# A two-layer kernel on one NeuronCore: one of four Strassen-style outputs is summed in PSUM, with a new order of products and of transfers

## The chip, the cores and the metric

The kernel runs on one NeuronCore of a Trainium2 chip. The time is the device time of one execution in microseconds (us). TensorE (PE) multiplies, ScalarE (ACT) and VectorE (DVE) copy and do elementwise work, SyncE (SP) only issues DMA transfers, and GpSimd (POOL) does nothing that matters here. Each engine runs its own list of instructions in the order in which it was written, and waits at semaphores for the others.

## What is computed

The reference runs attention, then a first block of four matrix products (`a = x @ w1`, `b = x @ w2`, `h = a * b @ w3`, `h @ w_out`), then a second block:

```python
def _moe2_ref(x, w_in, w_out) -> np.ndarray:
    h = x @ w_in
    g = h - np.tanh(h)
    return (g @ w_out).astype(np.float32)
```

There are 4608 tokens (8 batches of 512 rows and 256 rows of states), x has 512 columns, w_in is 512 x 2048 and w_out 2048 x 512. The change touches the second block alone.

## The kernel before

**Precision.** Every float32 product is made of three passes over split operands (`PASSES`: high by high, high by low, low by high), so each operand has a high and a low part (`yc_hi`, `yc_lo` for x; `wi` and `wz` hold both parts of the weights; `gsp` both parts of g).

**Pairs and steps.** The 8 batches are worked in 4 pairs (i = 0 to 3). For a pair, h = x @ w_in is done in 8 steps (p = 0 to 7; n = 8i + p). A step makes a 2 x 2 block of h: two tiles of 512 tokens by two groups of 128 features, with seven products in place of eight (Strassen's scheme in Winograd's form). Each product is 6 matmuls of 512 columns, in line L351. Two PSUM banks take them: `acc` (bank 0) and `diff` (bank 1):

- bank 0: P1, then P6 and P7 and P4 on top of it. ScalarE copies the sum away after P1 (`copy_s1`, L1537) and after P6 (`copy_su2`, L1543). VectorE's `add_c22` (L1757) makes output C22 after P7, and ScalarE's `copy_c21` (L1549) makes C21 after P4.
- bank 1: P5, then P3 on top of it. ScalarE copies P5 away (`copy_s5`, L1531), and VectorE's `add_c12` (L1752) makes C12 after P3. Then P2 starts the bank anew, and VectorE's `add_c11` (L1764) adds the saved copy of P1 to it, which is C11.

The outputs of a step lie in `h`: slots 0 and 1 (C12, C22) are of the pair's first tile, slots 2 and 3 (C11, C21) of the second. P1 also waits for its weights (`wi_in`).

**g = h - tanh(h).** Each tile of a step goes through a chain of ScalarE and VectorE instructions of 1024 columns. For the first tile: `square1` (L1556), `far1` (L1562) and `tanh1` (L1572) on ScalarE, `poly1` (L1769), `near1` (L1774), `select1` (L1780) and `rest1` (L1788) on VectorE, then `high1` (L1596) on ScalarE and `low1` (L1811) on VectorE, which split g. The second tile has the same with a 2. A step's chain runs beside the next step's products.

**The second product.** In step p, PE also does pieces of g @ w_out for the first tile: `first(i, f)` is feature group f, 12 matmuls (L1981) in two halves of 6, and accumulates into banks 4 to 7. In step p it does the second half-pair of group 2p - 3 and then group 2p - 2. After the last step comes `phase`: group 13 of the first tile, groups 0 and 1 of the second tile into banks 0 and 1, groups 14 and 15 of the first tile, groups 0 and 1 into banks 2 and 3. Then the second tile's groups 2 to 15 run; of its last four groups, the columns for banks 1 and 0 come first, and those for banks 2 and 3 are put between the products of the next pair's step 0, to cover its waits. The first half of step 0 of pair 0 is covered by the last work of the block before (`finish`).

In `phase`, the second tile's group 0 waits for `low2(i, 0)` (L1821) on VectorE. That instruction stands in `last_chain`, the list of elementwise work behind the last step, after the first half of the last step's first-tile chain, which is cut in halves of 512 columns there.

**Transfers.** SP issues all loads in one list: `wz` (512 KB, a ring of 6, one for each feature group of g @ w_out), `wi` (1792 KB, a ring of 2, one for each step), and between two pairs the x of the next pair (`load_y`, four transfers of 512 KB). A load waits at SP until its buffer is free, and everything behind it in the list waits too. `store_first` (L1460, 1 MB) stores the first tile's output; it waits for copies by ScalarE and VectorE. At the end of the last pair the 256 rows of states are worked between the groups, from `st_wi` and `st_wz`.

## Time and profile before

| | us |
|---|---|
| median of 3 runs | 1230.58 (1228.0 to 1233.69) |
| the profiled execution | 1225.78 |
| its span, first to last instruction | 1223.9 |
| PE busy in the span | 1197.6 |
| DVE busy | 837.0 |
| ACT busy | 620.4 |

The rest of the profiled execution, 1225.78 - 1223.9 = 1.9 us, lies before the first and after the last instruction. A matmul of 512 columns is shown with some 390 ns, but the next starts some 227 ns behind it: they are pipelined, and PE counts as busy without a break. A row of the timeline such as "x18" merges 18 instructions. In the lists of waits the engine named last is the one whose instruction ended the idle time.

### The profile page before, as it was taken

The page shows a single profiled execution, that of the slowest core. Times are in us where ns is not written, and L with a number is a line of the kernel's source. Part 1 is how long each engine was busy: PE and PEld are TensorE (multiplying, and loading weights), DVE is VectorE, ACT ScalarE, POOL GpSimd, SP SyncE. Part 2 cuts the span into 40 slices and gives each one's busy share as a digit, 9 for nine tenths or more (in the row PEclk, how much of TensorE's full clock was granted, in tenths as well). Part 3 has the DMA queues.
Part 4 walks back from the last instruction along what each step waited for, and adds up shares of the span by engine and source line. Part 5 has one row for each costly group of instructions (what it writes and reads, how often), then busy time and mean ns, then how long its engine had stood idle before and what let it go on. Part 6 is the DMA issues. An engine that isn't in the chain of part 4 may idle for free. (4 is left out here: it accounts for less than half of the span.)

```text
span 1223.9 us, 16635 instructions
## 1 busy us (share of the span) xinstructions
PE 1197.6 (98%) x6436; PEld 966.6 (79%) x6436; DVE 837.0 (68%) x970; ACT 620.4 (51%) x861; POOL 0.7 (0%) x7
## 2 busy tenths in 40 slices
PE   9999999999999999899999999999999999999998
PEld 6789777777777777688878788877888787888887
DVE  5666656656666655688874788864888847889543
ACT  6663433444444434466643666644666436666431
POOL 0000000000000000000000000000000000000000
PEclk9999999999999999999999999999999999999999
DMA  9931323323233235465583655674555846555883
GB/s 374 397 142 52 139 86 138 117 91 130 103 112 113 112 149 213 161 225 189 190 319 123 244 201 189 240 273 149 208 197 197 298 141 218 212 193 198 330 293 121
DMA packets 54462, 231.77 MB, mean 189 GB/s; under 512 B 5104, under 2 KB 6640, under 8 KB 50416
## 3 DMA queue, kind: packets, MB, share of 16 engines
q1 hardware_dynamic: 53632, 229.79, 51.3%
q8 instruction: 52, 0.85, 0.3%
q10 hardware_dynamic: 752, 0.92, 0.2%
q14 instruction: 26, 0.21, 0.0%
HBM read 187.70 MB, written 42.99 MB: 188 GB/s over the span
## 5 line engine op out<-in xcount | busy, mean ns | idle before, releaser
L351 PE MATMUL bank<-yc_hi,wi 128*128 128x512 f32 x896 | 297.1, 391 | 13.5 <-ACT snap L1537 5.8
L1981 PE MATMUL wide<-wz,gsp 128*128 128x512 f32 x1152 | 287.2, 389 | 0.0
L1981 PEld LDWEIGHTS wide<-wz,gsp 128*128 128x128 f32 x1152 | 216.3, 188 | 45.1
L351 PEld LDWEIGHTS bank<-yc_hi,wi 128*128 128x128 f32 x896 | 168.3, 188 | 52.1 <-ACT snap L1537 7.5
L351 PE MATMUL bank<-yc_lo,wi 128*128 128x512 f32 x448 | 174.5, 389 | 0.0
L1981 PE MATMUL bank<-wz,gsp 128*128 128x512 f32 x384 | 97.0, 395 | 5.5 <-DMA wz<-wz_parts 5.5
L1292 PE MATMUL wide<-psp_hi,w_hi 128*128 128x512 f32 x256 | 101.5, 397 | 0.3 <-DVE psp_lo L1205 0.2
L1292 PE MATMUL wide<-psp_lo,w_hi 128*128 128x512 f32 x256 | 99.8, 390 | 0.0
L1292 PE MATMUL wide<-psp_hi,w_lo 128*128 128x512 f32 x256 | 99.7, 389 | 0.0
L351 PEld LDWEIGHTS bank<-yc_lo,wi 128*128 128x128 f32 x448 | 84.2, 188 | 17.1
L1556 ACT ACTIVATE q<-h 128x1024 f32<-128x1024 f32 x32 | 34.0, 1062 | 111.6 <-issue 89.4
L1981 PEld LDWEIGHTS bank<-wz,gsp 128*128 128x128 f32 x384 | 70.5, 188 | 23.9 <-issue 6.2
L1130 ACT ACTIVATE psp_hi<-pm 128x512 fp32r<-128x512 f32 x64 | 40.5, 632 | 75.8 <-DVE pm L1203 75.8
L1607 ACT ACTIVATE gsp<-g 128x1024 fp32r<-128x1024 f32 x32 | 33.9, 1060 | 82.5 <-PE wide L1981 82.5
L1205 DVE TENSOR_TENSOR psp_lo<-pm,psp_hi 128x512 fp32r<-128x512 f32 x64 | 44.3, 693 | 44.7 <-ACT psp_hi L1130 44.7
L1821 DVE TENSOR_TENSOR gsp<-g,gsp 128x1024 fp32r<-128x1024 f32 x32 | 39.1, 1223 | 40.7 <-ACT gsp L1607 40.7
L1292 PEld LDWEIGHTS wide<-psp_hi,w_hi 128*128 128x128 f32 x256 | 48.0, 188 | 22.9 <-issue 11.7
L1203 DVE TENSOR_TENSOR pm<-am,bank 128x512 f32<-128x512 f32 x32 | 22.0, 686 | 56.2 <-ACT am L1126 55.6
L1126 ACT ACTIVATE am<-bank 128x512 f32<-128x512 f32 x32 | 19.1, 598 | 73.3 <-PE bank L1318 73.3
L1292 PEld LDWEIGHTS wide<-psp_hi,w_lo 128*128 128x128 f32 x256 | 48.1, 188 | 10.2
L1292 PEld LDWEIGHTS wide<-psp_lo,w_hi 128*128 128x128 f32 x256 | 48.1, 188 | 9.4
L1752 DVE TENSOR_TENSOR h<-bank,snap 128x512 f32<-128x512 f32 x32 | 22.1, 691 | 44.2 <-PE bank L351 43.4
(157 smaller groups left out, 2167.8 us busy)
## 6 DMA issues: line engine op xcount, KB each, us to landing
wz<-wz_parts SPq DMA_DIRECT2D x128, 512.0 KB, 5.9
wi<-wi_parts SPq DMA_DIRECT2D x32, 1792.0 KB, 7.8
wi_parts<-part_sp SPq DMA_DIRECT2D x16, 1024.0 KB, 4.8
xT<-in_x_cols SPq DMA_DIRECT2D x8, 1024.0 KB, 9.0
xs<-in_x_rows SPq DMA_DIRECT2D x8, 1024.0 KB, 8.4
wz_parts<-zpart_sp SPq DMA_DIRECT2D x16, 512.0 KB, 2.9
y_dram<-ysb SPq DMA_DIRECT2D x8, 1024.0 KB, 3.9
st_wi<-wi_parts SPq DMA_DIRECT2D x8, 1024.0 KB, 5.5
```

The source lines that it names most:

```text
L351: mm = pe.matmul(to, wi[:, s, op - 1, k, :], (self.y_hi, self.y_lo)[t][:, at, k, :], start=start and k + m == 0, stop=k == 1 and m == LAST ...
L1126: act.activation(am[:, :], pair[0], ACT.Copy).then_inc(a_copied, 1)
L1130: act.activation(psp[0][:, f % 2, :], pm[:, :], ACT.Copy).then_inc(p_hi, 1)
L1203: dve.tensor_tensor(pm[:, :], am[:, :], pair[1], ALU.mult).then_inc(p_done, 1)
L1205: dve.tensor_tensor(psp[1][:, f % 2, :], pm[:, :], plain(psp[0][:, f % 2, :]), ALU.subtract).then_inc(p_lo, 1)
L1292: mm = pe.matmul(py[c], w34[s][:, f, c * P:(c + 1) * P], psp[t][:, f % 2, :], start=f + m == 0, stop=f == NF1 - 1 and m == LAST)
L1556: act.activation(q[:, 0, :, :], h[:, 0:2, :], ACT.Square, scale=ROOT).then_inc(q1_done, 1)
L1607: act.activation(gsp[:, g_slot(1, p), 0, :, :], g2[:, 2 * p:2 * p + 2, :], ACT.Copy).then_inc(g2_hi, 2)
L1752: dve.tensor_tensor(h[:, 0, :], diff, snap[:, 2, :], ALU.add).then_inc(second.c12_added, 1)
L1821: dve.tensor_tensor(gsp[:, slot, 1, :, :], g2[:, 2 * p:2 * p + 2, :], plain(gsp[:, slot, 0, :, :]), ALU.subtract).then_inc(g2_lo, 2)
L1981: mm = pe.matmul(to, gsp[:, slot, s, f % 2, j * P:(j + 1) * P], second.wz[m % WZ][:, u, :], start=f + m2 == 0, stop=f == NF2 - 1 and m2 == ...
```

## The change

The sum for C11 moves into PSUM. `copy_s1` no longer copies P1 to `snap`, but from bank 0 into bank 1, and P2 accumulates onto it there (`start` is now False); `copy_c11` on ScalarE then copies the finished C11 out of bank 1. `add_c11` on VectorE is gone. The last two slots of `h` become two buffers of their own (`h_odd`), used in turn by even and odd steps.

The order of products in a step was P5, P1, P6, P3, P7, P2, P4; it becomes P1, P2, P6, P5, P7, P3, P4 (in step 0 of pairs 1 to 3 P4 comes before P3). P5 starts bank 1 anew and now waits for `c11_copied`. ScalarE and VectorE are put in a matching order: `tanh1` and `square2` of a step move behind the next step's `copy_s1`, `add_c12` moves to the end of VectorE's step, and `copy_c21`, `square1` and `far1` now end ScalarE's step. On SP the x of the next pair is loaded behind the load with number 19 instead of before number 18, and the `wi` for the next pair's step 1 behind number 25; in the last part `st_wi` for the state rows comes before loads 22 to 25.

The diff, cut to its core:

```diff
     def p5(self, pe, i, p):
         n = NP * i + p
-        pe.wait_ge(self.wi_in[n % 2], 16 * (n // 2 + 1))
-
-        after(pe, self.c11_added, n)
+        pe.wait_ge(self.c11_copied, n + 1)
         self.product(pe, i, p, self.diff, S1, T1, True, self.p5_done)
...
     def p2(self, pe, i, p):
 
-        pe.wait_ge(self.c12_added, NP * i + p + 1)
-        self.product(pe, i, p, self.diff, A12, B21, True, self.p2_done)
+        pe.wait_ge(self.s1_done, NP * i + p + 1)
+        self.product(pe, i, p, self.diff, A12, B21, False, self.p2_done)
...
         def copy_s1(n):
             act.wait_ge(second.p1_done, n + 1)
 
-            after(act, second.c11_added, n)
-            act.activation(snap[:, 1, :], acc, ACT.Copy).then_inc(second.s1_done, 1)
+            after(act, second.c12_added, n)
+            if n > 0 and n % NP == 0:
+
+                act.wait_ge(o2_dve, n // NP)
+            act.activation(diff, acc, ACT.Copy).then_inc(second.s1_done, 1)
+
+        def copy_c11(n):
+            act.wait_ge(second.p2_done, n + 1)
+
+            after(act, g2_done, n - 1)
+            act.activation(ho[n % 2][:, 0, :], diff, ACT.Copy).then_inc(second.c11_copied, 1)
```

ScalarE's step and what follows the last one:

```diff
         def step(i, p):
             n = NP * i + p
+            copy_s1(n)
+            tanh1(n - 1)
+            square2(n - 1)
+            copy_c11(n)
             far2(n - 1)
-            if p == 1:
-                copy_s1(n)
-                copy_s5(n)
-            else:
-                copy_s5(n)
-                copy_s1(n)
+            copy_su2(n)
             high1(n - 1)
             tanh2(n - 1)
-            copy_su2(n)
+            copy_s5(n)
             if p == NP - 1:
                 high2(i, 0)
+            copy_c21(n)
             square1(n)
             far1(n)
-            tanh1(n)
-            copy_c21(n)
-            square2(n)
 
         def last_chain(i):
             n = NP * i + NP - 1
+            tanh1(n)
+            square2(n)
             far2(n)
```

VectorE's step:

```diff
             low1(n - 1)
-            add_c12(n)
             near2(n - 1)
             add_c22(n)
             select2(n - 1)
             rest2(n - 1)
-            add_c11(n)
+            add_c12(n)
```

TensorE's first step of a pair (`column` is a part of the pair before's last groups) and its other steps:

```diff
         def first_step(i):
-            opening(i)
+            if i > 0:
+                pe.wait_ge(o2_act, 3 * i - 2)
+            second.p1(pe, i, 0)
             if i == 0:
                 finish(pe, range(2))
             else:
                 column(i - 1, 2, TAIL)
+            second.p2(pe, i, 0)
             second.p6(pe, i, 0)
...
+            second.p5(pe, i, 0)
+            second.p7(pe, i, 0)
+            if i > 0:
                 column(i - 1, 3, TAIL[2:])
-            second.p4(pe, i, 0)
-            second.p2(pe, i, 0)
+                second.p4(pe, i, 0)
+                second.p3(pe, i, 0)
+            else:
+                second.p3(pe, i, 0)
+                second.p4(pe, i, 0)
...
         def step(i, p):
-            if p == 1:
-                second.p1(pe, i, p)
-                second.p5(pe, i, p)
-            else:
-                second.p5(pe, i, p)
-                second.p1(pe, i, p)
+            second.p1(pe, i, p)
+            if p > 1:
                 first(i, 2 * p - 3, 0)
+            second.p2(pe, i, p)
             second.p6(pe, i, p)
-            second.p3(pe, i, p)
             if p > 1:
                 first(i, 2 * p - 3, 1)
+            second.p5(pe, i, p)
             second.p7(pe, i, p)
-            second.p2(pe, i, p)
             first(i, 2 * p - 2, 0)
+            second.p3(pe, i, p)
             second.p4(pe, i, p)
             first(i, 2 * p - 2, 1)
```

SP's list, between two pairs and in the last part:

```diff
                 load_wz(at + 2 * p + 3)
-                if n + 2 < NP * PAIRS:
+                if last and p >= NP - 2:
+                    load_states_wi(p - NP + 2)
+                elif p < NP - 1:
                     second.load_wi(sp, n + 2)
-                else:
-                    load_states_wi(n + 2 - NP * PAIRS)
-                if p == NP - 1 and not last:
-                    second.load_y(sp, i + 1)
                 load_wz(at + 2 * p + 4)
...
                 load_wz(at + 19)
+                second.load_y(sp, i + 1)
                 store_first(i)
-                for r in range(20, 2 * NF2 + 3):
+                for r in range(20, 26):
+                    load_wz(at + r)
+                second.load_wi(sp, n + 2)
+                for r in range(26, 2 * NF2 + 3):
                     load_wz(at + r)
...
-        for r in range(20, 26):
+        for r in range(20, 22):
             load_wz(at + r)
-        load_states_wi(2)
-        load_wz(at + 26)
-        load_states_wi(3)
-        load_wz(at + 27)
-        load_states_wi(4)
+        for s in range(2, 5):
+            load_states_wi(s)
+            load_wz(at + 20 + s)
```

**ScalarE at the end of pair 0**, from the last step's `copy_su2` on (bank0 and bank1 are `acc` and `diff`, wide0 is the buffer of tanh, h2_107 and h2_1_109 the outputs of the step). Before:

```order
L1543 ACTIVATE snap_108<-bank0 128x512 [waits c12_added,p6_done]
L1607 ACTIVATE gsp_111<-g2_110 128x1024 [waits l4_first,g2_done]
L1556 ACTIVATE q2_106<-h2_107 128x1024 [waits g1_done,c22_added,c12_added]
L1562 ACTIVATE far_109<-q2_106,cut_99 128x1024 [waits q1_done]
L1572 ACTIVATE wide0<-h2_107 128x1024 [waits sel2_done,c22_added,c12_added]
L1549 ACTIVATE h2_107<-bank0 128x512 [waits g2_done,p4_done]
L1579 ACTIVATE q2_106<-h2_107 128x1024 [waits g2_done,c21_copied,c11_added]
```

Now:

```order
L1534 ACTIVATE snap_110<-bank1 128x512 [waits c22_added,p5_done]
L1619 ACTIVATE gsp_113<-g2_112 128x1024 [waits l4_first,g2_done]
L1561 ACTIVATE h2_1_109<-bank0 128x512 [waits g2_done,p4_done]
L1568 ACTIVATE q2_106<-h2_107 128x1024 [waits g1_done,c22_added,c12_added]
L1574 ACTIVATE far_111<-q2_106,cut_99 128x1024 [waits q1_done]
L1584 ACTIVATE wide0<-h2_107 128x1024 [waits sel2_done,c22_added,c12_added]
L1591 ACTIVATE q2_106<-h2_1_109 128x1024 [waits g2_done,c21_copied,c11_copied]
```

`square1`, `far1` and `tanh1` stood ahead of the copy of bank 0 after P4; now they stand behind it, and `c12_added` comes after P3.

**TensorE in step 1 of pair 1**, the first matmul of each product and of the first piece of g @ w_out (bank0 is `acc`, bank1 is `diff`; wide1 holds banks 4 and 5). Before:

```order
L351 MATMUL bank0<-yc_hi_104,wi1_114 128x512 [waits c21_copied,wi_in1]
...
L351 MATMUL bank1<-yc_hi_104,wi1_114 128x512 [waits c11_added,wi_in1]
...
L351 MATMUL bank0<-yc_hi_104,wi1_114 128x512 [waits s1_done2]
...
L351 MATMUL bank1<-yc_hi_104,wi1_114 128x512 [waits s5_done]
...
L351 MATMUL bank0<-yc_hi_104,wi1_114 128x512 [waits su2_done]
...
L351 MATMUL bank1<-yc_hi_104,wi1_114 128x512 [waits c12_added]
...
L1981 MATMUL wide1<-wz2_117,gsp_111 128x512 [waits o1_act,o1_dve,wz_in2,g1_lo]
```

Now:

```order
L352 MATMUL bank0<-yc_hi_104,wi1_116 128x512 [waits c21_copied,wi_in1]
...
L352 MATMUL bank1<-yc_hi_104,wi1_116 128x512 [waits s1_done2]
...
L352 MATMUL bank0<-yc_hi_104,wi1_116 128x512 [waits s1_done2]
...
L352 MATMUL bank1<-yc_hi_104,wi1_116 128x512 [waits c11_copied]
...
L352 MATMUL bank0<-yc_hi_104,wi1_116 128x512 [waits su2_done]
...
L1984 MATMUL wide1<-wz2_119,gsp_113 128x512 [waits o1_act,o1_dve,wz_in2,g1_lo]
```

P1 (bank 0) is followed at once by P2 (bank 1), which waits for the copy of P1; five products stand ahead of the first piece of g @ w_out where six stood.

## Rows read from the trace of the kernel before

**Rows 1.** The page's first part: busy time, share of the span and instructions.

```profile
PE 1197.6 (98%) x6436; PEld 966.6 (79%) x6436; DVE 837.0 (68%) x970; ACT 620.4 (51%) x861; POOL 0.7 (0%) x7
```

**Rows 2.** Who waited for whom, PE: total us, times, longest.

```profile
PE bank L351 <- ACT snap L1537: 5.8, 4, 2.2
PE bank L351 <- ACT snap L1543: 5.7, 4, 1.6
PE bank L1981 <- DMA wz<-wz_parts: 5.5, 4, 1.9
PE bank L351 <- DVE h L1757: 2.0, 1, 2.0
...
PE wide L2069 <- DMA st_wi<-wi_parts: 1.0, 1, 1.0
```

**Rows 3.** Two stretches: busy time by engine, granted PE clock, DMA share, GB/s.

```profile
500.00:520.00 20.00, 14.87 (x63) 11.36 (x62) 13.46 (x15) 10.62 (x14) 0.00 (x0) 1.00 0.45 165
740.00:760.00 20.00, 20.00 (x90) 16.59 (x89) 17.33 (x16) 13.03 (x16) 0.00 (x0) 1.00 0.65 244
```

**Rows 4.** Timeline of a middle step, pair 1: start, duration, engine, line, operation.

```profile
721.63 0.39 PE L351 MATMUL bank<-yc_hi,wi 128*128 128x512 f32 x1
...
721.90 1.22 DVE L1769 SCALAR_TENSOR_TENSOR q<-q 128x1024 f32<-128x1024 f32 x1
...
722.06 0.60 ACT L1549 ACTIVATE h<-bank 128x512 f32<-128x512 f32 x1
...
722.74 1.06 ACT L1579 ACTIVATE q<-h 128x1024 f32<-128x1024 f32 x1
...
723.22 1.23 DVE L1774 SCALAR_TENSOR_TENSOR q<-q,h 128x1024 f32<-128x1024 f32 x1
...
723.83 1.15 ACT L1583 ACTIVATE far<-q,cut 128x1024 uint8<-128x1024 f32 x1
...
724.54 1.31 DVE L1780 COPY_PREDICATED q<-far,wide 128x1024 f32<-128x1024 uint8 x1
...
725.94 1.23 DVE L1788 TENSOR_TENSOR g<-h,q 128x1024 f32<-128x1024 f32 x1
...
727.25 1.07 ACT L1596 ACTIVATE gsp<-g 128x1024 fp32r<-128x1024 f32 x1 [0.52 <-DVE g L1788]
...
728.42 1.22 DVE L1811 TENSOR_TENSOR gsp<-g,gsp 128x1024 fp32r<-128x1024 f32 x1
```

**Rows 5.** Timeline where pair 1 begins, steps 0 and 1; idle before in brackets.

```profile
676.49 0.60 ACT L1549 ACTIVATE h<-bank 128x512 f32<-128x512 f32 x1 [0.40 <-PE bank L351]
...
676.98 1.14 ACT L1562 ACTIVATE far<-q,cut 128x1024 uint8<-128x1024 f32 x1
...
685.71 0.58 ACT L1543 ACTIVATE snap<-bank 128x512 f32<-128x512 f32 x1
...
686.34 0.50 PE L351 MATMUL bank<-yc_hi,wi 128*128 128x512 f32 x1 [1.56 <-ACT snap L1543]
686.39 0.69 DVE L1752 TENSOR_TENSOR h<-bank,snap 128x512 f32<-128x512 f32 x1 [0.20 <-ACT snap L1543]
```

**Rows 6.** Timeline where pair 0 ends.

```profile
612.34 4.24 PE L1981 MATMUL wide<-wz,gsp 128*128 128x512 f32 x18
612.38 0.68 DVE L1769 SCALAR_TENSOR_TENSOR q<-q 128x512 f32<-128x512 f32 x1
...
615.20 1.22 DVE L1821 TENSOR_TENSOR gsp<-g,gsp 128x1024 fp32r<-128x1024 f32 x1
...
616.48 3.02 PE L1981 MATMUL bank<-wz,gsp 128*128 128x512 f32 x12
```

**Rows 7.** Timeline behind it: the store, and PE's wait for a load.

```profile
628.73 0.34 SPq L1460 DMA_DIRECT2D out<-ysb  x1
...
635.19 1.62 PE L1981 MATMUL bank<-wz,gsp 128*128 128x512 f32 x6 [1.90 <-DMA wz<-wz_parts]
```

More of the change, by code:

```diff
@@ L300, in load_y @@
         after(sp, self.p4_done, NP * i)
-        after(sp, self.p2_done, NP * i)
+        after(sp, self.p3_done, NP * i)
         sp.wait_ge(self.y_out, 16 * (2 * i + 2))
@@ L1371, in stage_moe2 @@
     ob, h, q, far, snap, turn = second.ob, second.h, second.q, second.far, second.snap, second.turn
-    g1, g2, gsp = second.g1, second.g2, second.gsp
+    g1, g2, gsp, ho = second.g1, second.g2, second.gsp, second.h_odd
     k = 1024
@@ L1445, in load_states_wi @@
                 sp.wait_ge(second.p4_done, NP * PAIRS - 1 + s)
-                sp.wait_ge(second.p2_done, NP * PAIRS - 1 + s)
+                sp.wait_ge(second.p3_done, NP * PAIRS - 1 + s)
             else:
@@ L1497, in sync @@
         store_first(PAIRS - 1)
-        for r in range(20, 26):
+        for r in range(20, 22):
             load_wz(at + r)
-        load_states_wi(2)
-        load_wz(at + 26)
-        load_states_wi(3)
-        load_wz(at + 27)
-        load_states_wi(4)
-        load_wz(at + 28)
-        for s in range(3):
-            load_states_wz(s + 2)
-            load_states_wi(s + 5)
-            load_wz(at + 29 + s)
-        for s in range(5, NP):
-            load_states_wz(s)
+        for s in range(2, 5):
+            load_states_wi(s)
+            load_wz(at + 20 + s)
+        for s in range(5, NP):
+            load_states_wz(s - 3)
+            load_states_wi(s)
+            load_wz(at + 20 + s)
+        load_states_wz(5)
+        load_wz(at + 28)
+        load_wz(at + 29)
+        load_states_wz(6)
+        load_wz(at + 30)
+        load_wz(at + 31)
+        load_states_wz(7)
         sp.wait_ge(o2_act, 3 * PAIRS - 2)
@@ L1546, in copy_c21 @@
             act.wait_ge(second.p4_done, n + 1)
-            after(act, g2_done, n)
-            act.activation(h[:, 3, :], acc, ACT.Copy).then_inc(second.c21_copied, 1)
+            after(act, g2_done, n - 1)
+            act.activation(ho[n % 2][:, 1, :], acc, ACT.Copy).then_inc(second.c21_copied, 1)
         def square1(n):
@@ L1555, in square1 @@
             after(act, g1_done, 2 * n)
-            act.activation(q[:, 0, :, :], h[:, 0:2, :], ACT.Square, scale=ROOT).then_inc(q1_done, 1)
+            act.activation(q[:, 0, :, :], h[:, :, :], ACT.Square, scale=ROOT).then_inc(q1_done, 1)
         def far1(n):
@@ L1571, in tanh1 @@
                 after(act, o2_act, 3 * (n // NP))
-            act.activation(turn[:, :], h[:, 0:2, :].rearrange("p f s -> p (f s)"), ACT.Tanh).then_inc(tanh1_done, 1)
+            act.activation(turn[:, :], h[:, :, :].rearrange("p f s -> p (f s)"), ACT.Tanh).then_inc(tanh1_done, 1)
         def square2(n):
-            act.wait_ge(second.c11_added, n + 1)
+            act.wait_ge(second.c11_copied, n + 1)
             act.wait_ge(second.c21_copied, n + 1)
             after(act, g2_done, n)
-            act.activation(q[:, 1, :, :], h[:, 2:4, :], ACT.Square, scale=ROOT).then_inc(q2_done, 1)
+            act.activation(q[:, 1, :, :], ho[n % 2][:, :, :], ACT.Square, scale=ROOT).then_inc(q2_done, 1)
         def far2(n):
@@ L1633, in first_step @@
                 empty_second(i - 1, 2)
+            copy_c11(n)
             copy_su2(n)
-            square1(n)
+            copy_s5(n)
             if i > 0:
@@ L1751, in add_c12 @@
             dve.wait_ge(second.su2_done, n + 1)
+            after(dve, g1_done, 2 * n)
             dve.tensor_tensor(h[:, 0, :], diff, snap[:, 2, :], ALU.add).then_inc(second.c12_added, 1)
@@ L1757, in add_c22 @@
             dve.tensor_tensor(h[:, 1, :], acc, snap[:, 0, :], ALU.add).then_inc(second.c22_added, 1)
-        def add_c11(n):
-            dve.wait_ge(second.p2_done, n + 1)
-            dve.wait_ge(second.s1_done, n + 1)
-            after(dve, g2_done, n)
-            dve.tensor_tensor(h[:, 2, :], diff, snap[:, 1, :], ALU.add).then_inc(second.c11_added, 1)
         def poly1(n, fs):
@@ L1795, in near2 @@
             dve.wait_ge(u2_done, n + 1)
-            dve.scalar_tensor_tensor(q[:, 1, :, :], q[:, 1, :, :], 1.0, h[:, 2:4, :], ALU.add, ALU.mult).then_inc(near2_done, 1)
+            dve.scalar_tensor_tensor(q[:, 1, :, :], q[:, 1, :, :], 1.0, ho[n % 2][:, :, :], ALU.add, ALU.mult).then_inc(near2_done, 1)
         def select2(n):
@@ L1854, in step @@
             low1(n - 1)
-            add_c12(n)
             near2(n - 1)
@@ L1859, in step @@
             rest2(n - 1)
-            add_c11(n)
+            add_c12(n)
         def last_chain(i):
@@ L1975, in block @@
                     elif j == 1:
-                        pe.wait_ge(second.c11_added, NP * (i + 1))
+                        pe.wait_ge(second.c12_added, NP * (i + 1))
                     else:
@@ L2002, in tensor, with first_step @@
         TAIL = range(NF2 - 4, NF2)
-        def opening(i):
-            if i > 0:
-                pe.wait_ge(o2_dve, i)
-            second.p5(pe, i, 0)
+        def first_step(i):
             if i > 0:
@@ L2017, in first_step @@
                 column(i - 1, 2, TAIL)
+            second.p2(pe, i, 0)
             second.p6(pe, i, 0)
-            second.p3(pe, i, 0)
-            if i > 0:
-                column(i - 1, 3, TAIL[:2])
-            second.p7(pe, i, 0)
             if i == 0:
```

27 lines of the change are left out of this document (14 added, 13 removed).

## The prediction

> **What bounds the kernel now.** I read the page's first part first: TensorE is busy for 1197.6 of the span's 1223.9 us, VectorE and ScalarE for 68% and 51% [rows 1]. So time can only come from the 26 us in which TensorE sits idle, or be lost where TensorE begins to wait. The list of who waited for whom says where the second block's share lies: 5.8 + 5.7 us ahead of products for ScalarE's copies and 2.0 for VectorE, 13.5 us in nine waits; 5.5 us ahead of g  w_out for a weight load; and 1.0 us for `st_wi` in the last part [rows 2]. The nine waits all lie in steps 0 and 1 of the four pairs. A middle step has none: 20.00 of 20 us busy, against 14.87 where pair 0 begins [rows 3]. The reader is to see that the middle steps give nothing and can lose, and that each pair has a start and an end where the elementwise chain sets the pace.
>
> **The tools of the sum.** All gaps are start to start. A matmul slot is (4.24 - 0.39) / 17 = 0.2265 us [rows 6], a product six of them, 1.36 us. From the start of a product's last matmul to ScalarE's copy of it is 722.06 - 721.63 = 0.43; VectorE is taken alike. Square to far 1.09, poly to near 1.32, near to select 1.32, select to rest 1.40, rest to high 1.31, high to low 1.17 [rows 4] (two are the second tile's instructions, of the same shapes). A copy to the next, independent ScalarE instruction is 676.98 - 676.49 = 0.49, some 0.1 less than its duration [rows 5]. From ScalarE to VectorE is 0.10 (685.71 + 0.58 to 686.39), to PE 0.05, so far to poly is 1.15 + 0.10 = 1.25. A matmul that waited shows 0.50 in place of 0.39 [rows 5]: each wait of PE costs 0.11 more.
>
> **1. The end of a pair, four times.** Before, `square1` and `far1` of the last step ran ahead of `copy_c21`, and VectorE began the halved chain at 612.38, just as the last product ended; its low part ended at 616.42 and PE began at 616.48, where the slot was 612.34 + 18 x 0.2265 = 616.42 [rows 6]. Its 12 matmuls took 3.02 where 2.88 are due, so this place cost 0.20. Now the chain begins with `copy_c21` of the last product: 0.43 + 0.49 + 1.09 + 1.25, then four halved instructions, 615.20 - 612.38 = 2.82, and 1.22 for the low part [rows 6], then 0.05 + 0.11: 7.46 us from P4's last matmul. PE has 18 matmuls to cover it: 19 x 0.2265 = 4.30. The wait is 3.16, the loss 2.96 a pair, **+11.8**. What comes behind (groups 14 and 15, the store) hangs on the same VectorE list and moves with it.
>
> **2. The start of a pair.** Before: 13.5 + 9 x 0.11 = 14.5 us [rows 2, 5]. Now, pairs 1 to 3: (a) P1 of step 0 comes right behind the matmuls that fill bank 0, whose copy P5 used to cover: 0.43 + 0.60 + 0.05 + 0.11 - 0.23 = 0.96. (b) In step 1, P2 stands directly behind P1, and `copy_s1` stands behind `square1` and `far1`, which wait for `add_c12` after P3: 0.43 + 0.69 + 0.08 + 1.09 + 1.05 + 0.60 + 0.05 + 0.11 = 4.10, less 7 slots, 2.51. (c) Group 0 then waits for `low1`: 0.43 + 0.69 + 0.08 + 1.09 + 1.25 + 1.32 + 1.32 + 1.40 + 1.31 + 1.17 + 1.22 + 0.05 + 0.11 = 11.44, less 31 slots and (b), 9.53: 1.91. Sum 5.38. In pair 0 (a) is P1 of step 1 behind P4 (0.96), and two copies for the block before (0.49 each) stand between `copy_c21` and `square1`: (b) 4.80 - 2.55 = 2.25, (c) 12.14 - 10.23 = 1.91, sum 5.12. Together 3 x 5.38 + 5.12 = 21.3: **+6.8**.
>
> **3. The middle steps, 24 of them (p = 2 to 7).** VectorE loses an add of 0.69, ScalarE gains a copy of 0.60; neither is full, VectorE with 17.33 of 20 us before [rows 3]. But group 2p - 2 waits for `low1`, and its chain again starts at P4 of the step before: 0.43 + 0.49 + 1.09 + 1.25 + 1.32 + 1.32 + 1.40 + 1.31 + 1.17 + 1.22 + 0.05 + 0.11 = 11.16 [rows 4, 5], against 49 slots, 11.10. That is 0.06 a step, **+1.4**. It is a race within the rounding of its rows: if `square1` follows the copy after 0.68, as it did when it depended on it [rows 4], it is 0.25 a step and 6.0 in all; if 0.06 shorter, nothing. I take 0.49, since here they are independent.
>
> **4. The copy of P1 into bank 1.** No row shows ScalarE reading one bank and writing another. It is bounded by 0.58 to 0.60 (the copies to `snap`) and by 1.06, a whole instruction of 1024 columns. I take 0.60, the same shape. In the middle steps six matmuls cover it with some 0.3 us to spare. At 1.06 it would cost 0.46 at (b) four times and some 0.2 in each middle step, 6 us. Below 0.58 would give back a tenth of a microsecond. The Trainium skill ("ScalarE: Activation LUTs", "Step-by-step: what each stage is for") notes that ScalarE reaches PSUM faster than SBUF, which speaks for the low end; by it (b) would be shorter by some hundredths, and no row here shows a copy from bank to bank.
>
> **5. The transfers.** The wait of 1.90 us at the second tile's group 4 [rows 7] is for a load that SP issues behind the store, and the store waits for VectorE's last copies. Neither moved against the other, so the 5.5 us stay; the queue was empty of x by then, before as now. x itself is issued some 4 us later, and its first use is VectorE's own list, behind the chain of part 1. `wi` for step 1 goes behind load 25; step 1 is 40 us off. In the last part `st_wi` goes ahead of four loads of 512 KB, which are not needed for over 8 us, so the wait of 1.0 goes: **-1.1**. If the store should get through sooner, up to -5.9 more.
>
> **Sum:** 11.8 + 6.8 + 1.4 - 1.1 = +18.9. On the profiled execution, 1225.8 + 18.9 = 1244.7; that one is 4.8 us under the median of 1230.6, inside the runs' spread, so on the median it is **1249.5 us**, 1.5% slower.
>
> **Rivals.**
> *The middle steps bind.* Part 3's other end, or part 4's: +4.6 to +6, 1254 to 1256. For it: every link of the chain is in a row, and there is no slack. Against it: only one link would have to differ, and the row for the independent case says 0.49. 15%.
> *The transfers pay back.* The new order also takes the 5.5 us: 1249.5 - 5.9 = 1243.6. Against it: the load stands behind the store as before [rows 7]. 8%.
> *Even.* The end of the pair is covered after all (-11.8) and the loads too: 1232. It would need the last step's far flags before P4 has ended, which ScalarE's list forbids. 3%.
> *Faster.* The point of a PSUM sum is that bank 1 is free earlier and no add stands in the chain; if the waits at the pairs' starts went and the end were covered, 14.5 + 1.1 would be saved: 1215. It decides at the end of the pair: from where P4's last matmul starts, g's low part must be there within 4.30 us, and I count 7.46. 4%.
> *The clock.* The granted clock was 1.00 with 5.1 us of idle in 20 [rows 3], and the longest wait was 2.2. Waits of 3.2 are new. If the clock fell to 1.2 GHz for the 12 matmuls behind each, 12 x 0.2265 = 2.7 us each, 1249.5 + 10.9 = 1260. The Trainium skill ("TensorE: Matmul & The Clock Gate", "HAM oscillation — how this bites in real kernels") says that repeated idle of TensorE brings the half clock back; by this rule the new waits would be paid twice. The trace shows no such fall. 3%.
> My forecast has the rest, 67%.
>
> **The numbers.** A change of 0.5%, 6 us, is about what a measurement of this kernel can tell from none. Slower by more than that: forecast, middle steps, transfers, clock, 93%; within it 3%; faster 4%. The range takes the forecast, the transfers' end and the middle steps' end with the runs' spread: 1241 to 1257, which leaves out the last three rivals and a little of the others.
>
> **What would show it.** In the profile after: PE idle of some 3 us, four times, ahead of line L1984's bank matmuls, released by VectorE's `gsp` at L1826; at each pair's start a wait near 2.4 for `copy_s1` (L1543) and near 1.9 for `low1` (L1816); in the middle steps next to no idle (0.2 us a step would mean part 3's other end); the copy bank<-bank near 0.60; no wait for `st_wi`; 1.9 us for `wz` as before. If PE began group 0 of the second tile without a wait, the first step of the sum would be wrong, and with it the sign.

## The result and the profile after

The changed kernel takes 1252.54 us (median of 4 runs, 1251.73 to 1253.67). The kernel before, beside it, takes 1229.29 (4 runs, 1226.67 to 1233.69). The ratio is 1.0186, with a 95% interval of 1.0154 to 1.0219: 23 us slower. The forecast was 1249.5, between 1241 and 1257, so the sign and the range held. The profiled execution took 1251.73 us (span 1249.9) against 1225.78 (span 1223.9), 26 us more.

The first part of the page, to be held against [rows 1]:

```profile
PE 1207.9 (97%) x6436; PEld 968.9 (78%) x6436; DVE 813.4 (65%) x938; ACT 630.2 (50%) x893; POOL 0.7 (0%) x7
```

The edit did what it says: VectorE has 32 instructions and 23.6 us less, ScalarE 32 more and 9.8 us more. But TensorE's idle time grew from 26.3 to 42.0 us. With the same 6436 matmuls, its busy time grew too, by 10.3 us. Who waited for whom (total us, times, longest), to be held against [rows 2]:

```profile
PE bank L1984 <- DVE gsp L1826: 11.3, 4, 2.8
PE bank L352 <- ACT bank L1543: 8.4, 4, 2.2
PE wide L1984 <- DVE gsp L1816: 6.9, 6, 1.7
PE bank L1984 <- DMA wz<-wz_parts: 5.8, 3, 1.9
PE bank L352 <- ACT ysb L1636: 2.1, 3, 0.7
...
PE bank L352 <- ACT h L1561: 0.8, 1, 0.8
```

The first row is the new wait at the end of a pair. The second, third, fifth and sixth are the starts; the third also holds two short waits (0.15 and 0.19 us) in middle steps. The wz waits stayed (5.5 before) and the one for `st_wi` is gone. The timeline at the end of pair 0 (start, duration, engine, line), to be held against [rows 6]:

```profile
612.38 0.68 DVE L1764 TENSOR_TENSOR h<-bank,snap 128x512 f32<-128x512 f32 x1
612.54 4.24 PE L1984 MATMUL wide<-wz,gsp 128*128 128x512 f32 x18
612.74 0.60 ACT L1561 ACTIVATE h<-bank 128x512 f32<-128x512 f32 x1 [3.44 <-PE bank L352]
613.23 1.05 ACT L1568 ACTIVATE q<-h 128x1024 f32<-128x1024 f32 x1
...
615.50 0.69 DVE L1774 SCALAR_TENSOR_TENSOR q<-q 128x512 f32<-128x512 f32 x1 [2.44 <-ACT far L1574]
...
618.33 1.22 DVE L1826 TENSOR_TENSOR gsp<-g,gsp 128x1024 fp32r<-128x1024 f32 x1
...
619.60 1.19 PE L1984 MATMUL bank<-wz,gsp 128*128 128x512 f32 x4 [2.82 <-DVE gsp L1826]
```

The halved chain used to begin on VectorE at 612.38. Now it begins at 615.50, because `square1` starts only at 613.23. Two things hold it back, and they end almost together. It stands behind the copy of P4's output (L1561), and it needs C12, whose add (L1764) now ends VectorE's step and is done at 612.38 + 0.68 = 613.06. So `square1` ahead of the copy, and nothing else changed, could start no more than 0.17 us earlier. The distance from the end of the C12 add to `square1` is 0.13 to 0.17 us at every pair's end and in every middle step of this trace. TensorE has its 18 matmuls as cover and then waits.

The start of pair 1, from the timeline: first P1 of step 0, then P2 of step 1, then group 0.

```profile
668.23 0.50 PE L352 MATMUL bank<-yc_hi,wi 128*128 128x512 f32 x1 [0.69 <-ACT ysb L1636]
...
687.02 0.50 PE L352 MATMUL bank<-yc_hi,wi 128*128 128x512 f32 x1 [2.18 <-ACT bank L1543]
...
694.40 0.96 PE L1984 MATMUL wide<-wz,gsp 128*128 128x512 f32 x3 [1.65 <-DVE gsp L1816]
```

The added copy, from the view of line L1543 (min, median and max in ns):

```profile
L1543 ACT ACTIVATE bank<-bank x32: 577/582/582, 495.4 to 1132.0; 128x512 f32<-128x512 f32 x32
```

So bank to bank costs no more than bank to SBUF: 581 ns in the mean, against 581 to 598 for the four copies of the same shape to SBUF (lines L1534, L1555, L1549 and L1561). Middle steps (p = 2 to 7), from the timeline: the same group, one step apart.

```profile
537.20 1.52 PE L1984 MATMUL wide<-wz,gsp 128*128 128x512 f32 x6
...
552.25 1.52 PE L1984 MATMUL wide<-wz,gsp 128*128 128x512 f32 x6
...
740.00 1.66 PE L1984 MATMUL wide<-wz,gsp 128*128 128x512 f32 x6 [0.19 <-DVE gsp L1816]
```

A step takes 15.05 us. Its 66 matmuls would take 66 x 0.2265 = 14.95. In two of the steps 0.15 to 0.19 of wait shows on top. The kernel before takes 14.96 in each of its middle steps.

What the waits don't explain is the busy time. Stretches of 2 us (busy time by engine, granted clock, DMA share, GB/s):

```profile
638.00:640.00 2.00, 1.68 (x4) 1.42 (x5) 2.00 (x2) 1.46 (x2) 0.00 (x0) 0.59 1.03 422
640.00:642.00 2.00, 2.00 (x6) 1.54 (x6) 1.90 (x3) 0.00 (x0) 0.00 (x0) 0.56 1.03 424
...
972.00:974.00 2.00, 1.05 (x3) 0.85 (x4) 1.97 (x3) 0.43 (x1) 0.00 (x0) 0.72 0.96 352
974.00:976.00 2.00, 2.00 (x6) 1.61 (x5) 1.97 (x4) 0.98 (x1) 0.00 (x0) 0.50 0.93 252
```

Most of the other 3.5 us of busy time are matmuls that start late with too little idle before them to show, in the middle steps above all (24 x 0.1). The profiled execution of before has no fall. Other executions of that kernel have them: the mean granted clock was 1.000 for 1226.0 us, 0.997 to 0.999 for 1227.6 to 1229.6, and 0.992 to 0.996 for 1230.4 to 1232.8. The changed kernel's four runs had 0.990 to 0.994. The spread of the kernel before, 7 us, is mostly its clock.

### The profile page after: what moved, and what is told of

The parts are those of the page before. It is cut to its first block, busy times and chain, and to the rows that moved or that the text cites. A ratio compares the mean times of both kernels' runs of the same rounds, so it can differ in the third digit from the quotient of the medians.

```text
span 1249.9 us, 16601 instructions
## 1 busy us (share of the span) xinstructions
PE 1207.9 (97%) x6436; PEld 968.9 (78%) x6436; DVE 813.4 (65%) x938; ACT 630.2 (50%) x893; POOL 0.7 (0%) x7
## 4 chain that ended last, share of the span: by engine, by line
PE 87%; DVE 5%; ACT 3%; DMA 2%; issue 2%; SPq 0%; DVEq 0%; ACTq 0%
PE bank L352 21%; PE wide L1984 18%; PE wide L1291 14%; PE bank L1984 7%; PE wide L1317 7%; PE bank L1317 7%; PE bank L929 3%; PE wide L957 2%; PE wide L2067 2%; PE wide L2081 2%; DMA wz<-wz_parts 1%; PE bank L103 1%; PE wide L103 1%; ACT far L1574 1%; DVE q L1785 1%
## 5 line engine op out<-in xcount | busy, mean ns | idle before, releaser
L1984 PE MATMUL wide<-wz,gsp 128*128 128x512 f32 x1152 | 291.8, 393 | 6.9 <-DVE gsp L1816 6.9
L1984 PE MATMUL bank<-wz,gsp 128*128 128x512 f32 x384 | 101.5, 408 | 17.1 <-DVE gsp L1826 11.3
L1984 PEld LDWEIGHTS bank<-wz,gsp 128*128 128x128 f32 x384 | 73.3, 195 | 36.5 <-DVE gsp L1826 14.8
L1774 DVE SCALAR_TENSOR_TENSOR q<-q 128x1024 f32<-128x1024 f32 (+1 forms) x36 | 39.8, 1106 | 81.2 <-ACT far L1574 81.2
L1561 ACT ACTIVATE h<-bank 128x512 f32<-128x512 f32 x32 | 19.1, 598 | 124.3 <-PE bank L352 124.3
```

Source lines behind the costliest of these rows:

```text
L1774: dve.scalar_tensor_tensor(q[:, 0, fs, :], q[:, 0, fs, :], KAPPA, q[:, 0, fs, :], ALU.add, ALU.mult).then_inc(u1_done, fs.stop - fs.start)
L1984: mm = pe.matmul(to, gsp[:, slot, s, f % 2, j * P:(j + 1) * P], second.wz[m % WZ][:, u, :], start=f + m2 == 0, stop=f == NF2 - 1 and m2 == ...
```

## The experiments

**The transfers alone** (x1_transfers): the kernel before with only SP's new order.

```
-                for r in range(20, 2 * NF2 + 3):
+                second.load_y(sp, i + 1)
+                store_first(i)
+                for r in range(20, 26):
+                    load_wz(at + r)
+                second.load_wi(sp, n + 2)
...
+        for s in range(2, 5):
+            load_states_wi(s)
+            load_wz(at + 20 + s)
```

> The kernel before with the changed kernel's order of transfers and nothing else. Theory: the transfers have next to no part in the loss. The wait of 1.0 us for st_wi at the start of the last part goes, and the three waits of 1.8 to 1.9 us for a wz load (5.5 us) stay, since that load still stands behind the store: 1.1 us less than the kernel before, a ratio of 0.999. Rival 1: the new order pays back the wz waits as well: 6.6 us less, ratio 0.995. Rival 2: wi or x now come late somewhere, and part of the 26 us is theirs: ratio above 1.002, with a new wait of TensorE for wi or of ScalarE for x.

1228.92 us (10 runs, 1226.92 to 1232.71), ratio to before 1.0002 (0.9989 to 1.0015). TensorE's waits:

```profile
PE bank L351 <- ACT snap L1541: 5.8, 4, 2.2
PE bank L1985 <- DMA wz<-wz_parts: 5.8, 3, 1.9
PE bank L351 <- ACT snap L1547: 4.7, 3, 1.6
PE bank L351 <- DVE h L1761: 2.0, 1, 2.0
```

The `st_wi` wait is gone and the wz waits stayed, as the theory says. The gain of 1.1 us is below what the times can show. The transfers have no part in the loss that the times can show. This trace also shows the clock's falls in the kernel before's own waits, one behind the first wait of step 1 in pair 0 and three behind the wz waits:

```profile
514.00:516.00 2.00, 2.00 (x7) 1.59 (x7) 2.00 (x2) 0.95 (x2) 0.00 (x0) 0.70 0.90 231
516.00:518.00 2.00, 2.00 (x6) 1.52 (x6) 1.57 (x2) 1.79 (x3) 0.00 (x0) 0.50 1.05 436
...
638.00:640.00 2.00, 2.00 (x6) 1.62 (x5) 1.90 (x3) 0.00 (x0) 0.00 (x0) 0.50 1.04 426
```

**The last step in the old order** (x5_last_old): the changed kernel, where in step 7 alone three things go back at once: P3 comes early, VectorE's add for C12 stands first, and `square1` no longer stands behind the copy.

```
+            if p == NP - 1:
+                copy_s5(n)
+                high1(n - 1)
+                tanh2(n - 1)
+                high2(i, 0)
+                square1(n)
+                far1(n)
+                tanh1(n)
+                copy_c21(n)
+                return
...
+            if p == NP - 1:
+                second.p5(pe, i, p)
+                first(i, 2 * p - 3, 1)
+                second.p3(pe, i, p)
+                second.p7(pe, i, p)
...
```

> The changed kernel, with the last step of each pair in an order like the one before: P3 ahead of P7 and P4, ScalarE's square, far and tanh of the even half ahead of the copy of P4's output, VectorE's C12 add first in the step; the PSUM sum and all else stay. Theory: the wait at a pair's end is a matter of where the even half's chain begins, and not of the PSUM sum. The four waits of 2.8 us fall to about 1.0 us (4.1 in all), a new wait of 0.65 us for C22's copy appears in each last step: 8 us less than the changed kernel by the idle alone, ratio to it 0.993, to the kernel before 1.012. Rival 1: the waits were also what lowered TensorE's clock there, so 1.7 us more come back: 10 us less. Rival 2: the wait does not hang on that chain (VectorE's low part is late for another reason): four waits of 2.8 us stay, time as the changed kernel's.

1240.23 us (1238.99 to 1240.41), ratio to before 1.0084 (1.0068 to 1.0101): 12.3 less than the changed kernel.

```profile
PE bank L1998 <- DMA wz<-wz_parts: 5.7, 3, 1.9
PE bank L1998 <- DVE gsp L1833: 2.9, 4, 0.7
PE wide L1998 <- DVE gsp L1823: 2.7, 6, 1.6
```

The waits at the pair's end went from 11.3 to 2.9 us, so the place is right, and so is the theory: the wait hangs on where the first tile's chain begins in the last step. It is no property of the PSUM sum. Which of the three moves did it the run does not tell. By the row of C12's add above, the copy's place alone would have given next to nothing. The new wait of 0.65 us that I had expected does not show. Five falls of the clock stand in this trace, but three of them (510, 858, 1032 us) lie between the wait for P1's copy and the wait for `low1` behind it, and that one shrank from 1.65 to some 0.23 us in those pairs. Such a fall costs 1.7 - 1.4 = 0.3 us. With its falls taken off in this way the span is 1238.4 - 5 x 1.7 + 3 x 1.4 = 1234.1, against 1243.1 for the changed kernel. So the waits are worth 9.0 of the 12.3 us, and some 3 are clock. I had expected 8 to 10.

**The wait filled with matmuls** (x6_dummies): 12 matmuls that nobody reads, in the wait at the end of pairs 0 to 2.

```
+            if i < PAIRS - 1:
+                pe.wait_ge(second.c12_added, NP * (i + 1))
+                for _ in range(12):
+                    pe.matmul(bank[1], second.y_hi[:, B11, 0, 0:P], second.y_hi[:, B11, 1, :], start=True, stop=True)
```

> The changed kernel, with 12 matmuls into bank 1 whose result nobody reads, at the end of pairs 0 to 2, in the place where TensorE waits 2.8 us for VectorE's low part. They wait only for the add that empties bank 1, so they should fill the wait and delay nothing: by the chain the end stays where it was, TensorE's idle falls by 8 us and its busy time grows by 8. Theory: the falls of the granted clock hang on idle of TensorE just ahead of them. Then the stretch at half clock at 972 to 976 us goes and with it 1.7 us, while those behind the three wz waits stay (3 x 1.7 us): 1.7 us less than the changed kernel. Rival 1: all four falls hang on idle summed over more of the program, so that all go: 6.8 us less. Rival 2: the falls have nothing to do with the pair's end: same time within 0.5 us, and the falls at the same places.

1246.72 us (1246.35 to 1247.87), ratio 1.0142 (1.0126 to 1.0157): 5.8 less than the changed kernel, with 36 matmuls more. The mean granted clock was 0.996 to 0.999.

```profile
PE bank L352 <- ACT bank L1543: 8.4, 4, 2.2
PE wide L1984 <- DVE gsp L1816: 6.7, 5, 1.7
PE bank L1984 <- DMA wz<-wz_parts: 5.8, 3, 1.9
PE bank L1984 <- DVE gsp L1826: 2.8, 1, 2.8
```

The other waits are as they were, and the trace holds one fall in place of four: span 1245.0 less 1.7 is 1243.3, against 1249.9 less 6.8 = 1243.1. Without its falls the changed kernel takes the same time with these matmuls as without them, so all of the gain is clock. It is nearer to the first rival than to my theory. Whether a fall hangs on more than the wait just ahead of it this does not show. The same three wz waits of 1.9 us brought three falls in the changed kernel's trace and one here, but they also brought three in x1_transfers, where no wait stands at the pair's end, and the two waits of 1.9 us for loads in the trace of the kernel before brought none.

**The order without the PSUM sum** (x7c): P1 goes to SBUF as before, and VectorE adds.

```
-            act.activation(diff, acc, ACT.Copy).then_inc(second.s1_done, 1)
+            act.activation(snap[:, 1, :], acc, ACT.Copy).then_inc(second.s1_done, 1)
...
-        self.product(pe, i, p, self.diff, A12, B21, False, self.p2_done)
+        self.product(pe, i, p, self.diff, A12, B21, True, self.p2_done)
...
+            dve.tensor_tensor(ho[n % 2][:, 0, :], diff, snap[:, 1, :], ALU.add).then_inc(second.c11_copied, 1)
```

> The changed kernel without the PSUM sum: ScalarE copies P1 to SBUF as before, P2 starts its own sum in bank 1, and VectorE adds the two between select and rest of the step before; new order of products and of transfers as in the changed kernel. Theory: the new order alone carries the loss, and the PSUM sum takes part of it back, since without it an add of 0.69 us stands in VectorE's chain ahead of the low part for which TensorE waits in every step: 12 us more than the changed kernel (1264.5, ratio to it 1.010), of which about 1.7 us a pair in the middle steps and 2 us where step 1 waits. Rival 1: the PSUM sum costs more than it saves (its copy and wait of 1.0 us in the chain of P2): time under the changed kernel's. Rival 2: the add hides beside other work: same time within 1 us.

1265.40 us (1264.60 to 1266.98), ratio 1.0294 (1.0278 to 1.0309): 12.9 more than the changed kernel, where 12 was expected, at about the same clock (0.989 to 0.991).

```profile
PE bank L1986 <- DVE gsp L1826: 11.3, 4, 2.8
PE bank L352 <- DVE h L1769: 9.9, 4, 2.5
PE wide L1986 <- DVE gsp L1816: 6.6, 27, 0.6
...
549.42 1.65 PE L1986 MATMUL wide<-wz,gsp 128*128 128x512 f32 x6 [0.18 <-DVE gsp L1816]
```

Every middle step now waits, and takes 15.45 us in place of 15.05, which makes 24 x 0.4 = 9.6 of the 12.9. So the loss belongs to the new order of products and of the lists that go with it, and in that order the PSUM sum is worth 13 us against an add at this place, between select and rest. What the add costs at another place in VectorE's list is not measured. The PSUM sum can't be tried in the old order, where P5 and P3 use bank 1 between P1 and P2.

**How much slack the middle steps have** (x9_double_c21): the copy of P4's output done twice in steps 2 to 6.

```
+            if 2 <= n % NP < NP - 1:
+                act.activation(snap[:, 1, :], acc, ACT.Copy)
```

> The changed kernel with ScalarE's copy of P4's output done twice in the steps 2 to 6 of each pair, 20 times in all (the first one's result is read by nobody). Theory: the chain copy, square, far, poly, near, select, rest, high, low binds each middle step; the half of a copy that a next ScalarE instruction waits for, 0.49 us, shows in full less what slack there is: the period of a middle step grows from 15.05 to 15.48 or so, a wait for low1's part in front of line L1984 shows in each, and the whole is 8.7 us longer than the changed kernel. Rival 1: the middle steps are bound by TensorE alone, and the 0.1 us that a step is longer than before comes from elsewhere: no change. Rival 2: only the overlap counts: 20 x 0.58 = 11.6 us.

1265.84 us (1261.11 to 1266.26), 13.3 more than the changed kernel. The profiled executions, whose clocks are alike (0.992 and 0.994), differ by 9.3. One step from the timeline:

```profile
537.37 1.52 PE L1986 MATMUL wide<-wz,gsp 128*128 128x512 f32 x6
...
552.91 1.30 PE L1986 MATMUL wide<-wz,gsp 128*128 128x512 f32 x5
```

15.54 us in place of 15.05: the whole 0.49 by which a copy holds up the next ScalarE instruction shows in each step, 20 x 0.49 = 9.8. The chain binds the middle steps with no slack at all; the rest of the median's growth is clock (0.985 to 0.992).

**The load ahead of the store** (x3_after_wz20 on the changed kernel, x2_before_wz20 on x1_transfers):

```
+                load_wz(at + 20)
                 store_first(i)
-                for r in range(20, 26):
+                for r in range(21, 26):
```

> The changed kernel with one load of wz (the 21st of a pair) issued ahead of the store of the first tile instead of behind it; slots and semaphores stay. Theory: the three waits of 1.92 us are TensorE waiting for that load because the store ahead of it in the queue waits for VectorE: they go, 5.8 us and 3 x 0.11 for the matmuls that waited, and the falls of the clock behind them go too: 6 to 11 us less than the changed kernel. Rival 1: the waits go but the falls of the clock move to the waits that are left (pair's end, step 1): 6 us less, mean granted clock still under 0.994. Rival 2: the load is bound by its slot (the matmuls that read it before), not by the store: waits stay.

1245.40 us (1243.78 to 1246.11), 7.1 less than the changed kernel. The wz waits are gone, 3 x (1.93 + 0.27) = 6.6 (the 0.27 is worked out in the next section). The falls are not: the mean granted clock is 0.990 to 0.993, and in the trace they now stand at all four pair ends and at two waits of step 1, for example

```profile
968.00:970.00 2.00, 1.80 (x4) 1.49 (x5) 1.93 (x4) 0.00 (x0) 0.00 (x0) 0.50 1.05 307
1142.00:1144.00 2.00, 1.39 (x3) 1.17 (x4) 1.93 (x4) 0.08 (x1) 0.00 (x0) 0.50 0.97 322
```

That is rival 1.

> The kernel before with the new order of transfers and the 21st load of wz ahead of the store, so that of its waits only those in steps 0 and 1 of a pair are left. Theory: 1.1 us for st_wi and 5.8 us for wz come off, 7 us less than the kernel before by the waits alone, ratio 0.994, and the falls of the clock, where some are left, lie at the starts of pairs. Rival 1: the clock falls hang on idle in sum, so they go altogether, and the executions agree within 1 us at 1217: ratio 0.991. Rival 2: another load comes late instead: ratio 0.999.

1221.23 us (1218.93 to 1222.24), ratio to before 0.9931 (0.9908 to 0.9953), clock 0.997 to 0.999. The theory said 0.994; the first rival's 0.991 lies at the interval's edge, but its steady executions at 1217 did not come.

**Load and filled wait together** (x16_dummies_wz20):

> The changed kernel with the load ahead of the store and with the 12 unread matmuls in the wait at the end of pairs 0 to 2. Theory: a fall of the clock needs more idle than one wait of 2 us gives; with the waits at the pairs' ends filled and the wz waits gone, those left are 0.7, 2.2 and 1.7 us within 30 us at each pair's start and 2.8 at the end of pair 3. x6_dummies without the wz waits: 1246.7 - 5.8 - 0.3 = 1240.6 and a mean granted clock of 0.998 or more. Rival: the clock falls behind any wait near 2 us, in some executions and not in others; then the waits of step 1 take over, clock 0.993 to 0.996, 1242 to 1244.

1239.68 us (1238.53 to 1241.49), ratio 1.0082 (1.0065 to 1.0099), clock 0.996 to 0.997. With this run the two causes stand in a square:

| | pair ends unfilled | filled |
|---|---|---|
| wz waits there | 1252.5, clock 0.990 to 0.994 | 1246.7, 0.996 to 0.999 |
| wz waits gone | 1245.4, 0.990 to 0.993 | 1239.7, 0.996 to 0.997 |

The load is worth 7.1 and 7.0 and does not lift the clock. The filled waits are worth 5.8 and 5.7 and lift it. So in the changed kernel most of what costs clock hangs on the waits of 2.8 us. (x5_last_old cut the same waits to 0.7 us and its mean clock stayed at 0.991 to 0.994, but three of the five falls in its trace stand where they cost little.) The time came near the theory's 1240.6; the clock came as the rival has it. The theory behind it, that one wait of 2 us is not enough for a fall, did not hold. One of the two falls in this trace stands behind the wait of 2.18 us in step 1 of pair 1, and in x1_transfers three falls stand behind waits of 1.9 us with no other wait in the 100 us ahead of them.

**Both repairs** (x15_after_both: x5_last_old and the load):

> The changed kernel with both repairs, the old order of the last step (x5_last_old) and the load ahead of the store (x3_after_wz20). Theory: the two add up. By the waits alone x5_last_old took off 9 us and x3_after_wz20 6: 1252.5 - 15 = 1237, less 1 to 3 us of clock: 1235, a ratio to the kernel before of 1.005. Rival 1: the clock comes back in full with so few long waits left: 1230, 1.000. Rival 2: the falls of the clock move to the 2.2 us waits of step 1 and cost in full: 1238, 1.007.

1230.92 us (10 runs, 1230.39 to 1231.16), ratio 1.0012 (1.0003 to 1.0022): the time of rival 1, though not its full clock. Of the 23 us all but some 1.7 are back, with the PSUM sum in place, but part of that is the load, which x2_before_wz20 shows to be worth as much without it. Against the old kernel with the same load, 1221.23 us, the new scheme is still 10 us behind. The ten executions lie within 0.8 us although their clocks go from 0.994 to 0.999. The trace shows a reason. Behind the wait for P1's copy the clock falls, and the group behind it, which waits 1.64 us where pair 1 begins, here, in pair 2, finds `low1` done:

```profile
852.35 0.50 PE L352 MATMUL bank<-yc_hi,wi 128*128 128x512 f32 x1 [2.18 <-ACT bank L1544]
...
859.73 1.66 PE L1999 MATMUL wide<-wz,gsp 128*128 128x512 f32 x6
...
854.00:856.00 2.00, 2.00 (x6) 1.57 (x5) 1.82 (x3) 1.78 (x3) 0.00 (x0) 0.50 1.00 406
```

**The old sums with better order** (x13_starts, x14_more): x2_before_wz20 with ScalarE's list of step 1 in a new order, and then, in x14_more, two moves more.

```
+            if p == 1:
+                copy_s1(n)
+                far2(n - 1)
+                copy_s5(n)
+                copy_su2(n)
+                high1(n - 1)
+                tanh2(n - 1)
...
+            if p == 1:
+                first(i, 0)
+                second.p2(pe, i, p)
+                second.p4(pe, i, p)
+                return
...
             add_c12(n)
+            add_c22(n)
             if i == 0:
                 after_first(dve)
-            add_c22(n)
```

> The kernel of x2_before_wz20 with a new order of ScalarE's work in step 1 of each pair alone: the copy of P1 ahead of far2, the copies of P5 and of P6 ahead of high1 and tanh2. No sum in PSUM, the products in the order before. Theory: of the 13.5 us of waits in steps 0 and 1 most hang on the order of ScalarE's list, not on bank 1's being emptied by a copy: 3.4 us less than x2_before_wz20 by the chain, 10 us less than the kernel before, ratio 0.991, and with so little idle left no fall of the clock: executions within 1.5 us of each other. Rival 1: far2 comes later and VectorE's select of the odd half with it, which shows as a wait for bank 1 behind it: no gain over x2. Rival 2: the clock falls as before: spread of 6 us and a median 2 to 3 us above.

1216.47 us (1214.70 to 1220.14), ratio 0.9899 (0.9871 to 0.9926): the gain came as expected (4.8 us under x2_before_wz20, where 3.4 was expected), the steadiness did not, with clocks from 0.995 to 1.000. TensorE's waits:

```profile
PE bank L351 <- DVE h L1761: 7.6, 4, 2.4
PE bank L351 <- DVE h L1766: 2.0, 1, 2.0
```

> The kernel of x13_starts with two further changes of order: in step 1 of each pair g @ w_out's group 0 stands whole ahead of P2 and P4, and in step 0 VectorE's add for C22 stands ahead of its copies for the block before. Theory: the waits of 1.7 us for C12's add in step 1 stay as they are in cause, but group 0's second half stands ahead of them as cover, 0.3 us a pair, and the 1.98 us wait of P4 in pair 0 falls by the copies' part, some 0.9 us: 2 us less than x13_starts, 1214.5, ratio to the kernel before 0.988. Rival 1: nothing is gained, since the waits hang on VectorE's list and only move to the next product: 1216.5, 0.990. Rival 2: the copies for the block before come late for its last transfer and x: slower than x13_starts.

1211.63 us (1211.46 to 1212.05), ratio 0.9857 (0.9843 to 0.9872): the fastest version, 17.6 us under the kernel before and 40.9 under the changed one. I had expected 1214.5. The waits:

```profile
PE wide L1990 <- DVE gsp L1820: 4.1, 4, 1.2
PE wide L876 <- POOL ident L633: 1.5, 1, 1.5
...
PE bank L351 <- ACT snap L1542: 1.0, 1, 1.0
```

Against x13_starts the waits in the second block fell from 9.5 to 5.1 us, more than the 2 expected, and the clock stayed at 1.000 in all four executions. No wait is longer than 1.5 us here.

## Why the prediction was right, point by point

**How the working compares.** Take the falls off each profiled execution: 1249.9 - 6.8 = 1243.1 against 1223.9, +19.2 us. The sum said +18.9. It is that close by luck in part: in it the starts were 1.6 too dear and the middle steps 1.7 too cheap, and the two cancel. The forecast time is close by luck too. The medians lie 23.2 us apart, 4.3 more than the sum; the times differ by only 3, since the median of before was 1230.6 over the three runs of that time and is 1229.3 over four.

**The cost of a wait.** The prediction charged a wait of before with its shown idle and 0.11. But the idle is counted from the end of the last matmul, 0.39 after its start, where a slot is 0.2265. So a wait delays TensorE by the shown figure plus 0.16 plus 0.11 = 0.27. Before, nine waits in the starts make 13.5 + 9 x 0.27 = 15.9 us and not 14.5. That is the step that failed in part 2; what the prediction worked in slots, the kernel after, came out right.

**1. The pair's end.** Shown 2.82; in slots, 619.60 - (612.54 + 18 x 0.2265) + 0.11 = 3.09 a pair, where 3.16 stood. Less the 0.20 of before, 4 x 2.89 = +11.6 (11.8 predicted). x5_last_old shows that the late start of the chain is the cause. The prediction began that chain with `copy_c21` alone. It did end last, but C12's add ended within 0.17 us of it, and that second path the prediction did not price.

**2. The starts.** For pairs 1 to 3: 0.69, 2.18 and 1.65 shown, with 0.27 each 0.96, 2.45 and 1.92 (0.96, 2.51 and 1.91 predicted). Pair 0, first wait for line L1561: 1.05, 2.14 and 1.93, together 5.12 (5.12 predicted). In all 3 x 5.33 + 5.12 = 21.1, less 15.9: +5.2 and not +6.8, by the step above.

**3. The middle steps.** 15.05 - 14.95 = 0.10 a step (0.06 predicted), 2.4 in all, and 0.7 more in the two steps that show a wait (their periods are some 0.35 longer): +3.1 and not +1.4. The choice of 0.49 for the copy was right, and x9_double_c21 measured it. That the steps have no slack was right too. With 3.1 / 24 = 0.13 a step the outcome lies between the forecast and the rival's 0.25.

**4. The copy bank to bank.** 0.58, against 0.60 taken: 581 ns in the mean here, and 581 for the copy to `snap` in line L1534 of the same kernel. The Trainium skill ("ScalarE: Activation LUTs", "Step-by-step: what each stage is for") has ScalarE faster to PSUM than to SBUF. These two lines do not show it; the other three copies to SBUF took 588 to 598 ns, so the most it can be worth here is 17 ns.

**5. The transfers.** `st_wi` gone, with the 0.27 some 1.3; the wz waits unchanged. x1_transfers shows both.

In sum 11.6 + 5.2 + 3.1 - 1.3 = 18.6; other idle time grew by 0.4, most of it behind TensorE's last matmul, and 0.2 stay unplaced.

**The clock.** What the forecast missed is here: 4.0 of the 4.3 us between its +18.9 and the medians' +23.2. It was a rival at 3%, priced at 10.9 us, with the argument that the trace of before shows no fall. That argument was the weak step: one execution without a fall says little, since 12 of the 13 runs of before beside x1_transfers have a mean clock under 1.000. Its offset of 4.8 us from the profiled execution to the median, which I called the runs' spread, was for the most part the clock of before. On the medians the falls cost 1229.3 - 1225.8 = 3.5 us before. After, it is 1252.5 - 1.9 (what lies around the span) - 1243.1 = 7.5. So 4.0 of the 23.2 us are clock and 19.2 are the waits. A fall cost 1.7 us and not 2.7, and came in some waits and not in all. The Trainium skill ("TensorE: Matmul & The Clock Gate", "HAM oscillation — how this bites in real kernels") says that idle of TensorE that comes again and again brings the half clock again and again. The traces agree, with falls behind waits of 1.9 to 2.8 us, though the same waits often brought none. The page's example has longer waits than any here; by the traces shorter ones can do it too.

**The rivals.** That the PSUM sum makes bank 1 free earlier did not matter: in the lists of waits TensorE waits nowhere for C11 to leave the bank, before or after. Its worth is in VectorE's chain (x7c). The pair's end was not covered (2.82 us, four times), so neither was the even case.

What stays open: why the same wait brings a fall in one execution and none in the next. What the traces of all these kernels have in common is this. Each of the 39 falls ahead of TensorE's last matmul began within a wait of 1.9 to 2.8 us or at most some 1.5 us behind its end, none behind a shorter one, and x14_more, whose longest wait is 1.5 us, had a clock of 1.000 in all four executions.

## What to carry to other kernels

When an order of work moves, follow the chain that begins at the last product of a stage and count the matmuls that cover it, in slots: here that gave each wait of the changed kernel to within some 0.1 us before any run. Look for a second path that ends just behind the first, since a repair of one alone gives nothing. How busy an engine is does not say what an instruction on it costs: the same add of 0.69 us ended none of TensorE's waits in the kernel before, and cost 13 us where it stood in the chain that TensorE waits for (x7c). What counts is what stands ahead of the instruction that TensorE waits for: a new order of loads and of a few instructions in the old kernel gave 17.6 us, where the new scheme cost 23. And look at the mean granted clock of several executions, since a kernel whose TensorE waits 2 us again and again has a price that a single trace may not show.

## What was unexpected of the hardware

- A fall of the granted clock to 1.2 GHz came in equal pieces: 1.7 us of lost time each, in 36 of the traces' 39 falls, and twice as much (3.4) in three, all three at waits of 2.8 us.
- A fall that lies ahead of another wait cost almost nothing: in x5_last_old the wait behind it shrank from 1.65 to 0.23 us.
- 36 matmuls that nobody reads made the kernel 5.8 us faster, by the clock alone (mean 0.996 to 0.999 in place of 0.990 to 0.994).
- TensorE summed P2 onto values that ScalarE had written into the PSUM bank, in all 32 steps, and reading one bank while writing another cost nothing extra: 581 ns, against 581 to 598 to SBUF.
